# Due counts at the 11th chunk, an earlier split of w1, and the tables between the first turn and its subtraction

### What is the reference?

```python
# filter: w = softmax(weight, axis=-1);  out[s] = sum_k w[h, k] * x[s - 6 + k]
def _moe_ref(x, w_gate, w1, w2):                  # x (14336, 192), w1 (8, 192, 1024), w2 (8, 1024, 192)
    logits = x @ w_gate
    expert_idx = np.argmax(logits, axis=1)
    probs = softmax(logits); gate_w = probs[np.arange(N), expert_idx]
    for e in range(E):
        mask = expert_idx == e
        h = np.maximum(x[mask] @ w1[e], 0.0)
        out[mask] = gate_w[mask, None] * (h @ w2[e])
def _moe2_ref(x, w_gate, w_noise, noise, w1, w2):
    noisy_logits = x @ w_gate + np.log1p(np.exp(x @ w_noise)) * noise
    # the two highest of 8, softmax over the two, the weighted sum of both experts
```

### What does the change do?

The counts that `early_slots` needs are taken at chunks 4 to 10 (counting from 0) instead of 4 to 13, the last one being copied to all remaining columns, so that `early_slots` runs after chunk 10 instead of after chunk 13; a slot that is not full before chunk 10 gets the due count 15. The four pieces of expert 0's w1 are split on ACT in chunks 10 and 11 (two each) instead of one in each of 10 to 13, and on DVE in chunks 11 and 12 (one pair of pieces each) instead of in 12 and 14. `low_gates(1)` and `tables(0)` change places around the first turn: before, the order on DVE was `low_gates(1)`, `turn_x(0)`, `split_x(0)`, `tables(0)`; after, it is `turn_x(0)`, `tables(0)`, `split_x(0)`, `low_gates(1)`. PE waits for `low_gates(1)` before the third of four groups of layer 1 of slot 0, whose accumulator is the bank that `low_gates` reads.

```diff
-W1_HIGH_AT, W1_LOW_AT, W2_HIGH_AT = 10, 11, {14: (0, 1)}
+W1_HIGH_AT, W1_LOW_AT, W2_HIGH_AT = {10: (0, 1), 11: (2, 3)}, {11: (0, 1), 12: (2, 3)}, {14: (0, 1)}
-EARLY_AT = list(range(4, CHUNKS - 1))
-DUE_COLUMNS = len(EARLY_AT) + 1
+EARLY_AT = list(range(4, CHUNKS - 4))
+DUE_COLUMNS = CHUNKS - EARLY_AT[0]
...
-                if W1_HIGH_AT <= c < W1_HIGH_AT + PAIRS:
-                    split_w1_h(0, c - W1_HIGH_AT)
+                for p in W1_HIGH_AT.get(c, ()):
+                    split_w1_h(0, p)
...
-                    V.tensor_copy(first_count[:, :, k], bank[2][0:1, RANKS:RANKS + EARLY_EXPERTS])
                     if c == EARLY_AT[-1]:
-                        link(V.tensor_copy(first_count[:, :, k + 1], bank[2][0:1, RANKS:RANKS + EARLY_EXPERTS]))
+                        link(V.tensor_copy(first_count[:, :, k:], bc(bank[2][0:1, RANKS:RANKS + EARLY_EXPERTS].unsqueeze(2),
+                                                                     [1, EARLY_EXPERTS, DUE_COLUMNS - k])))
+                    else:
+                        V.tensor_copy(first_count[:, :, k], bank[2][0:1, RANKS:RANKS + EARLY_EXPERTS])
...
-                if W1_LOW_AT <= c < W1_LOW_AT + PAIRS:
-                    split_w1_l(0, c - W1_LOW_AT)
+                for p in W1_LOW_AT.get(c, ()):
+                    split_w1_l(0, p)
...
                 if m == 0:
                     place_first(CHUNKS - 1, last_chunk)
-                    low_gates(1)
...
                 turn_x(0)
+                if m == 0:
+                    tables(m)
                 split_x(0)
+                if m == 0:
+                    low_gates(1)
...
-                if m == 0:
-                    tables(m)
                 dve.wait_ge(tables_ready[m], 1)
...
                 for p in range(PAIRS):
+                    if (m, p) == (0, 2):
+                        pe.wait_ge(gates_low, 2)
                     layer1(0, p)
```

### What did one profiled run look like?

How to read it: one execution, slowest core, us unless ns; L and a number is a source line. 1 busy time by engine, 2 the same in 40 slices (tenths; PEclk the granted TensorE clock), 3 DMA queues, 4 the chain that set the end, 5 groups by cost and what they waited for, 6 DMA issues and landing times.

```text
span 1894.9 us, 50409 instructions
## 1 busy us (share of the span) xinstructions
PE 1822.2 (96%) x13552; PEld 1764.2 (93%) x13552; DVE 1281.6 (68%) x3619; ACT 874.9 (46%) x1958; POOL 855.6 (45%) x1239
## 2 busy tenths in 40 slices
PE   9978999999999999699999999999999999999997
PEld 6648999999999999699999999999999999999997
DVE  5777888888888888755655655655655656656555
ACT  5554555545555455344443443443443434434343
POOL 4888655554444444433333333333333333333333
PEclk9999999999999999899999999999999999999999
DMA  8745544544444343544444444544544544544443
GB/s 288 224 122 148 132 119 122 135 100 120 112 105 118 93 124 86 137 68 50 77 67 50 80 65 51 93 50 51 93 51 52 93 51 54 90 51 75 70 51 40
DMA packets 503377, 178.02 MB, mean 94 GB/s; under 512 B 441383, under 2 KB 484791, under 8 KB 501047
## 3 DMA queue, kind: packets, MB, share of 16 engines
q1 hardware_dynamic: 452135, 118.55, 30.6%
q0 software_dynamic: 51072, 58.70, 17.2%
q10 hardware_dynamic: 144, 0.49, 0.1%
HBM read 102.10 MB, written 78.07 MB: 95 GB/s over the span
## 4 chain that ended last, share of the span: by engine, by line
PE 82%; DVE 7%; issue 5%; SPq 2%; DVEq 1%; DMA 1%; ACT 1%; POOL 0%; ACTq 0%; POOLq 0%
PE bank L1223 27%; PE bank L1224 12%; PE bank L1204 8%; PE bank L1207 8%; PE bank L1208 8%; PE bank L1206 7%; PE bank L1205 7%; DVE h_l L921 2%; PE bank L1075 2%; PE bank L1151 1%; SPq L363 1%; DMA blocks<-rows_of_mixture 0%; PE bank L1138 0%; DVEq L281 0%; DVE w1hs L719 0%
## 5 line engine op out<-in xcount | busy, mean ns | idle before, releaser
L1223 PE MATMUL bank<-w2hl,h_h 128*128 128x384 f32 (+1 forms) x2832 | 849.3, 364 | 24.8 <-DVE h_l L921 24.2
L1224 PE MATMUL bank<-w2hl,h_l 128*128 128x192 f32 (+1 forms) x2832 | 720.6, 254 | 0.0
L1223 PEld LDWEIGHTS bank<-w2hl,h_h 128*128 128x128 f32 x2832 | 532.4, 188 | 34.1 <-DVE h_l L921 31.2
L613 ACT ACTIVATE h_h<-bank 128x512 fp32r<-128x512 f32 x708 | 422.8, 597 | 295.1 <-PE bank L1208 275.2
L921 DVE SCALAR_TENSOR_TENSOR h_l<-bank,h_h 128x512 fp32r<-128x512 f32 x708 | 484.2, 685 | 110.7 <-ACT h_h L613 57.5
L1371 POOL DMA_INDIRECT out<-y,at_c x232 | 363.0, 1565 | 401.8 <-DVE y L916 347.7
L1224 PEld LDWEIGHTS bank<-w2hl,h_l 128*128 128x128 f32 x2832 | 541.2, 191 | 0.0
L1204 PE MATMUL bank<-x_hl,w1hs 128*128 128x256 f32 x1416 | 405.8, 287 | 16.6 <-DVE x_hl L894 16.2
L1207 PE MATMUL bank<-x_hl,w1hs 128*128 128x256 f32 x1416 | 403.1, 285 | 0.0
L1206 PE MATMUL bank<-x_hl,w1hs 128*128 128x256 f32 x1416 | 400.9, 283 | 0.0
L1208 PE MATMUL bank<-x_hl,w1hs 128*128 128x256 f32 x1416 | 400.7, 283 | 0.0
(11 more groups left out here) (197 smaller groups left out, 1466.5 us busy)
## 6 DMA issues: line engine op xcount, KB each, us to landing
blocks<-rows_of_mixture SPq DMA_DIRECT2D x716, 64.0 KB
raw<-in_w_of_both SPq DMA_DIRECT2D x18, 1024.0 KB, 5.4
raw<-in_w_of_both SPq DMA_DIRECT2D x18, 768.0 KB
out<-zeros SPq DMA_DIRECT2D x62, 192.0 KB, 9.5
x_in<-in_x SPq DMA_DIRECT2D x15, 768.0 KB, 6.2
raw<-in_moe_w_turned SPq DMA_DIRECT2D x8, 768.0 KB
rows_of_mixture<-pad_rows SPq DMA_DIRECT2D x22, 208.0 KB, 2.1
rows_of_mixture<-x_in,pos POOLq DMA_INDIRECT x248
```

The lines of the kernel that those rows point to most:

```text
L613: nc.scalar.activation(h_h[:, 2 * p:2 * p + 2, :].rearrange("p c t -> p (c t)"), bank[1 + p][:], ACT.Relu).then_inc(hh_ready[m], 1)
L1223: T.matmul(dst, h_h[:, c, tok], both, start=(c == 0), stop=False)
L1224: last = T.matmul(bank[5 + a][:, 0:width], h_l[:, c, tok], w2hl[:, c, 0:width], start=False, stop=(c == F // P - 1))
```

### How long did it take before?

| what | value |
| --- | --- |
| time, median of 3 runs | 1895.11 us (1893.85 to 1896.73) |
| the profiled execution: its own time, its span | 1896.63 us, 1894.9 us |
| busy share of the span | PE 96%, PEld 93%, DVE 68%, ACT 46%, POOL 45% |
| the chain that ended last, by engine | PE 82%, DVE 7%, issue 5%, SP's queue 2%, others 1% or less each |
| PE busy from 100 to 120 us, and from 120 to 140 us | 19.81 us, 8.48 us |
| PE busy from 140 to 160 us, and from 240 to 280 us | 14.73 us, 38.68 us |
| granted PE clock from 120 to 140 us, and from 140 to 160 us | 0.84, 0.76 of full |

### What did the forecast say?

The prediction took DVE's path to the tables to set the start of all slots, with PE bounding the loop after. Removing 4.7 us, less 0.5 us given back, gains 4.2 us: 1890.9 us, between 1889.0 and 1893.9.

### Faster or slower?

The kernel now needs 2.3% more time.

The changed kernel takes 1938.32 us (median; 1936.97 to 1938.68), beside 1894.57 us for the kernel before. The ratio is 1.0228, with a 95% interval of 1.0215 to 1.0241: 43.75 us slower.

The account below looks back on a forecast made before the run.

Parts of the forecast that it names:

- the strongest way to a slower kernel: Load of expert 0's fourth slot, full only at chunk 10 or later: waits for all 15 chunks, some 48 us, about 1943 us.
- The sum of the gain: On DVE's path to the tables: 4.7 us removed, so the tables end at about 140.7 instead of 145.37 us.
- the w1 split: DVE after chunk 14: two instructions of about 0.69 us splitting w1 leave the path to the tables, 1.4 us.
- the low gates: DVE before the first turn: `low_gates(1)` leaves the path to the tables, 0.68 us.
- the wait for the DMA: DVE before the first turn: waiting for slot 0's rows goes, 0.91 us, as their load is issued some 20 us sooner.
- the gap: DVE between turn and tables, 141.24 to 142.54: 1.3 us removed, which held ACT's half and the subtraction.
- the 0.4 us for `early_slots` and its copy: DVE's path to the tables: `early_slots` and its copy leave it, about 0.4 us.
- the moved work fits into DVE's idle time: DVE in chunks 10 to 12: work moved there, about 1.1 and 1.4 us, should fit into idle time.
- Layer 1 of slot 0: First slot's layer 1: gains only about 1.3 us, as its subtraction now stands behind the tables.
- slots 1 to 3 follow at SP's pace: SP's loads after the tables: slot 1's load moves the whole 4.7 us, and the next slots follow as SP issues.
- The loop keeps it: Loop over slots after the tables: bound by PE from there on, it keeps the gain of 4.2 us.
- The ring: POOL's ring buffer at slot 7, free at 225.49: ACT waits some 2.4 us, mostly hidden by slack; 0.5 us taken off.

### Why was the prediction wrong?

**The main cause.** A slot is 256 rows of one expert, and the load of an early slot waits until POOL has scattered as many chunks as its due count says. Expert 0's fourth slot is not full when the last count is taken, before chunk 10, so it is given the due count 15 and its load waits for the scatters of all 15 chunks: it was issued at 214.74 us, 1.5 us after POOL had marked the last chunk as landed at 213.26, instead of at 172.31. PE was idle for 47.8 us in one piece, and the kernel took 43.75 us more. With nothing but the earlier last count put into the kernel before, it took 1939.68 us against 1896.59, a ratio of 1.0229 beside 1.0228 for the whole change. With the last count taken one chunk later, at chunk 11, the changed kernel took 1893.69 us, and the wait for the last mark was gone.

**The step that failed.** The forecast was a gain of 4.2 us, to 1890.9 us. It named this very wait as the strongest way to a slower kernel, with 48 us and 1943 us, and gave all slower outcomes together a chance of 0.06; that weight is what was wrong. The price was close: SP waited 47.8 us for the last mark. But the load would otherwise have gone out 4.6 us sooner than before, which 1943 = 1895 + 48 leaves out, so it came 42.4 us later and the kernel took 1938.32 us. The weight rested on the fourth slot being full before chunk 10, for which the forecast had no row. The trace of before speaks against it. The timeline of SP's issues there, at the end of mixture 1, shows the last part of the loop, what is left of expert 0 after its first four slots:

```profile
753.34 3.16 SPq L363 DMA_DIRECT2D blocks<-rows_of_mixture  x4
...
758.97 0.42 SPq L356 DMA_DIRECT2D rows_of_mixture<-pad_rows  x1
...
761.19 0.35 SPq L307 DMA_DIRECT2D out<-zeros  x1
765.72 3.01 SPq L363 DMA_DIRECT2D blocks<-rows_of_mixture  x4
...
771.78 0.36 SPq L307 DMA_DIRECT2D out<-zeros  x1
782.79 2.73 SPq L363 DMA_DIRECT2D blocks<-rows_of_mixture  x4
```

A part issues its padding with its first slot and one store of zeros for each slot. After 758.97 there are two such stores before mixture 2's first load at 782.79, so this part has two slots and expert 0 six in all. That is at most 6 x 256 = 1536 rows, 102.4 a chunk, and so at most some 1024 before chunk 10 if they come evenly: just the 1024 that four full slots hold, at the very best. And the load itself, issued at 172.31, lay between the 11th mark at 167.26 and the 12th at 179.82, which shows only that 11 chunks were enough, not that 10 were. By these lines, with rows that come evenly, the slow case was the likelier one.

**The sum of the gain held in the main.** The forecast was that the tables, for which all loops over slots wait, end 4.7 us sooner; they ended at 141.13 instead of 145.37 us, 4.2 us sooner. From the start of chunk 14 on DVE (133.72 us, before 133.33) to the end of the tables the way became 4.6 us shorter, where the forecast's terms for the w1 split, the low gates, the wait for the DMA and the gap make 4.3. The term that did not come is the 0.4 us for `early_slots` and its copy. In the kernel before, `early_slots` held DVE from 132.20 to 133.33 us, right before chunk 14; with it gone, DVE waited 1.15 us for PE there, and chunk 14 began no sooner. Of the 0.39 us by which it began later, 0.31 us stand already at the start of chunk 10 (104.37 instead of 104.06 us), ahead of all that was moved, so they are a difference between two executions. How far such differences go shows in the run that puts only three slots of expert 0 first and is the same up to this point: there the tables ended at 140.22 us, 5.2 us sooner than before. That the moved work fits into DVE's idle time was not quite right: chunk 13 began 0.73 us later, 0.42 without those 0.31.

Layer 1 of slot 0 began 0.9 us sooner (141.78 instead of 142.68 us), where 1.3 was forecast. That slots 1 to 3 follow at SP's pace held for slots 1 and 2, whose loads were 4.4 and 4.6 us sooner. With counts up to chunk 11, slot 3's load was issued 3.4 us sooner, held for 1.1 us by the 11th mark, and the time fell by 2.7 us (0.9 to 4.5 by the interval).

**The loop keeps it.** The forecast was that the loop, bound by PE, keeps the gain. With counts up to chunk 11, loads were 3.2 to 3.6 us sooner from slot 3 to slot 14, and 2.2 us sooner at slot 15 (291.63 instead of 293.88 us). In between, PE's granted clock fell to 0.50 in that run and stayed at 1.00 in the kernel before; the windows of the two, in this order:

```profile
282.00:284.00 2.00, 2.00 (x10) 1.97 (x10) 0.71 (x6) 0.76 (x2) 1.00 (x3) 0.50 0.51 104
```

```profile
282.00:284.00 2.00, 1.51 (x10) 1.31 (x10) 1.90 (x6) 0.26 (x1) 0.99 (x3) 1.00 0.95 380
```

At 448 to 450 us it is the kernel before that shows 0.50, and behind that spell the distance is 3.4 us again; at the end of these two traces it is 2.4 us. So spells of 1.4 us come and go between executions, and a gain of this size is seen at the end only over many runs.

**The ring.** The forecast took off 0.5 us because ACT might wait for POOL's ring buffer at slot 7. With counts up to chunk 11, ACT took that buffer at 224.22 us, and POOL had freed it at 223.55. No wait shows, as POOL ended the first stage's scatters at 213.71 there instead of 215.37; its last wait for scatters to land was 1.55 us instead of 2.78. Why that was shorter was not tried.

**The parts.** Splitting w1 earlier and making the tables before the subtraction and the low gates, with the counts as they were, gained about 2 us (ratio 0.9989, interval 0.9979 to 0.9999). The earlier first load adds to that only while the last count is late enough for the slots that the stage then asks for.

### What carries over to other kernels?

A wait count that is worked out from data and sampled early has a cliff: what is not known at the last sample has to be taken for the worst, here 15 chunks for 11, and the price is the distance between the two in the producer's time (marks at 167.88 and 213.26 us), not the time of a sample. Before moving such a sample earlier, work out for each consumer which sample it needs, from the sizes that the trace shows (slots per expert, the marks of the producer), and not from a mean over all experts: the mean of 14336 / 8 = 1792 rows would have the fourth slot full within nine chunks, and expert 0 has at most 1536. Where the consumer's order is free, asking first for what is surely complete makes the cliff small: with three slots of expert 0 first the same early counts took as long as the kernel before (1897.10 us, ratio 1.0006, 0.9997 to 1.0016), though 3.4 us longer than four slots with counts for one chunk more.

### What did the runs show of the hardware?

The first work after the long wait ran at the lower of PE's two clock levels. The granted clock was 0.50 of full, 1.2 GHz, from 180 to 220 us, while PE did nothing, still 0.50 from 224 to 226 us with PE busy all the time, and 0.82 in the mean from 220 to 240 us. The same layer 2 products took 0.37 us ahead of the pause and 0.59 us after it (PE's timeline); below them the windows of the kernel after, with the busy time of each engine, the granted clock, the DMA share and GB/s:

```profile
170.14 0.37 PE L1226 MATMUL bank<-w2hl,h_h 128*128 128x416 f32 x1
...
222.14 0.59 PE L1226 MATMUL bank<-w2hl,h_h 128*128 128x416 f32 x1
```

```profile
160.00:180.00 20.00, 11.81 (x90) 11.42 (x88) 7.80 (x30) 4.84 (x13) 16.12 (x28) 0.90 0.44 122
180.00:200.00 20.00, 0.00 (x0) 0.00 (x0) 0.00 (x0) 0.00 (x0) 16.17 (x29) 0.50 0.24 65
200.00:220.00 20.00, 0.00 (x0) 0.00 (x0) 0.20 (x1) 0.00 (x0) 11.41 (x22) 0.50 0.24 53
220.00:240.00 20.00, 17.43 (x111) 16.90 (x112) 15.47 (x50) 11.82 (x32) 11.60 (x20) 0.82 0.37 86
...
224.00:226.00 2.00, 2.00 (x12) 2.00 (x11) 0.75 (x2) 0.76 (x2) 0.99 (x3) 0.50 0.40 88
```

The Trainium skill says on its page "Advanced Engine Details and Errata", in the section "Clock Domains", that PE's array is gated to 1.2 GHz when idle; the 0.50 in the two windows without a matmul agrees. The distance to the kernel before grew from 42.4 us at slot 3's load to 44.0 us at slot 5's, in the stretch with this clock; what part of it is the clock's was not measured by itself.

The scatters go hardly faster when the core is otherwise still. POOL was busy for 16.17 us of 20 from 180 to 200 us with PE, DVE and ACT idle, and for 16.31 us in the kernel before with them at work. From the 12th mark to the 13th it took 12.26 us in the still core (180.15 to 192.41) and 12.85 us in the kernel before (179.82 to 192.67), where some of the eight scatters held POOL for longer than 1.00 us, one for 1.41 us; in the still core each took 1.00 us. So it is POOL's own pace, some 12.3 us for a chunk's scatters, that sets what a wait for one more chunk costs.
